# Four small tiles placed behind the accumulators, and VectorE's order in an expert's first pair

## The edit

The tiles pr, pr_sum, pr_rec and tick are declared behind o_acc and no longer between g_lo and w_lo. For every expert but the first, the three weighing additions of the expert before stand behind the low parts of C21 and C22 in VectorE's order, and no longer in front of them.

```diff
--- before.py
+++ after.py
@@ -83,10 +83,6 @@
         att.close()
         g_hi = sb("g_hi", [P, RING, NB], F32R)
         g_lo = sb("g_lo", [P, RING, NB], F32R)
-        pr = sb("pr", [P, T // P, E])
-        pr_sum = sb("pr_sum", [P, T // P])
-        pr_rec = sb("pr_rec", [P, T // P])
-        tick = sb("tick", [P, 4])
 
         att = ExitStack()
         asb("early_lows", [P, FIRST, UNIT])
@@ -122,6 +118,10 @@
         combos = asb("combos", [P, 4, 2, NB])
         att.close()
         o_acc = sb("o_acc", [P, T // P, DM])
+        pr = sb("pr", [P, T // P, E])
+        pr_sum = sb("pr_sum", [P, T // P])
+        pr_rec = sb("pr_rec", [P, T // P])
+        tick = sb("tick", [P, 4])
 
         ps = ctx.enter_context(nc.psum_tensor("ps", [P, 8, 512], F32))
         TB, SLB, SDB, OUTB = 0, 2, 4, 6
@@ -878,10 +878,10 @@
                 low_relu(first + C11, h1, first + C11 + 1)
                 if q == 0:
                     end1()
-                elif p == 0:
-                    weigh(e - 1, BLOCKS - 1)
                 low_relu(first + C21, h0, first + C21 + 1)
                 low_relu(first + C22, kept(SUM_C22), first + C22 + 1)
+                if q and p == 0:
+                    weigh(e - 1, BLOCKS - 1)
 
             def last_tiles(e):
                 for f in range(FT2):
```

## The program it belongs to

```python
h = x @ w_in                                  # 512 -> 2048
x = (h * sigmoid(h)) @ w_out                  # 2048 -> 512
p = domain_probs / (domain_probs.sum(-1, keepdims=True) + 1e-09)
for e in range(4):
    h = np.maximum(x @ w1[e], 0.0)            # 512 -> 1024
    out += p[:, e:e + 1] * (h @ w2[e])        # 1024 -> 512
```

## Where the time went without the edit

| what | value |
|---|---|
| median of three runs | 655.13 us (652.37 to 657.44) |
| the profiled execution: its own time / its span | 657.15 us / 655.4 us |
| TensorE busy (PE) | 642.4 us, 98% of the span |
| VectorE / ScalarE / GpSimd busy | 181.5 / 223.0 / 270.2 us |
| granted TensorE clock, mean | 0.995 |
| TensorE busy, 60 to 250 us | 190.0 of 190.0 us |
| TensorE busy, 300 to 600 us | 298.9 of 300.0 us |
| TensorE waits at L999 for VectorE's g_lo (L846) | 1.3 us in 4 waits, the longest 0.4 us |

### Profiler output for the unedited kernel

One profiled execution on the slowest core, in us unless ns is written; L12 is line 12 of the kernel. 1 busy time (PEld: TensorE's weight loads), 2 busy tenths in 40 slices (PEclk: granted clock), 3 DMA queues, 4 the chain that ended last, 5 costly groups with the idle time before them and its releaser, 6 DMA issues.

```text
span 655.4 us, 10913 instructions
## 1 busy us (share of the span) xinstructions
PE 642.4 (98%) x4545; PEld 592.5 (90%) x4545; DVE 181.5 (28%) x332; ACT 223.0 (34%) x456; POOL 270.2 (41%) x218
## 2 busy tenths in 40 slices
PE   8989999999999999999999999999999999999997
PEld 6768999999999999989989899899888899899896
DVE  6756311111111111322231322321332321322311
ACT  4557644232214443532114332123332123332110
POOL 4797686000006377661009761009661018661000
PEclk9979999999999999999999999999999999999999
DMA  8784334100000012021001320002320003200111
GB/s 277 190 228 122 125 102 143 50 1 1 0 1 1 0 45 86 19 71 41 1 0 65 103 69 23 0 1 68 125 65 1 0 2 97 96 1 0 49 49 48
DMA packets 11240, 38.76 MB, mean 59 GB/s; under 512 B 1536, under 2 KB 1536, under 8 KB 11200
## 3 DMA queue, kind: packets, MB, share of 16 engines
q1 hardware_dynamic: 11200, 38.19, 18.7%
HBM read 35.83 MB, written 2.36 MB: 58 GB/s over the span
## 4 chain that ended last, share of the span: by engine, by line
PE 91%; POOL 3%; issue 2%; DVE 2%; DMA 1%; ACT 1%; SPq 0%; POOLq 0%; DVEq 0%; ACTq 0%
PE ps L999 56%; PE ps L1012 15%; PE ps L1058 15%; DVE o_acc L863 1%; PE ps L984 1%; DMA w_raw<-w 1%; PE ps L991 1%; POOL v L378 1%; PE ps L909 1%; PE ps L912 1%; PE ps L950 1%; ACT w_hi L505 0%; POOL w_lo L411 0%; DVE g_lo L846 0%; PE ps L957 0%
## 5 line engine op out<-in xcount | busy, mean ns | idle before, releaser
L411 POOL TENSOR_TENSOR w_lo<-w_raw,w_hi 128x1024 fp32r<-128x1024 f32 (+2 forms) x60 | 116.8, 1955 | 149.3 <-ACT w_hi L505 149.1
L999 PE MATMUL ps<-w_hi,g_hi 128*128 128x512 f32 x288 | 113.4, 394 | 0.0
L999 PE MATMUL ps<-w_hi,g_lo 128*128 128x512 f32 x288 | 113.3, 393 | 0.0
L999 PE MATMUL ps<-w_lo,g_hi 128*128 128x512 f32 x288 | 113.2, 393 | 0.0
L643 ACT ACTIVATE g_hi<-ps 128x384 fp32r<-128x384 f32 x80 | 38.2, 489 | 138.2 <-PE ps L999 123.8
L846 DVE SCALAR_TENSOR_TENSOR g_lo<-ps,g_hi 128x384 fp32r<-128x384 f32 x80 | 43.4, 555 | 111.1 <-ACT g_hi L643 111.1
L816 DVE TENSOR_TENSOR g_lo<-ps,g_hi 128x384 fp32r<-128x384 f32 x48 | 26.7, 557 | 165.3 <-ACT ps L620 165.3
L411 POOL TENSOR_TENSOR w_lo<-xr,w_hi 128x1024 fp32r<-128x1024 f32 (+1 forms) x17 | 40.4, 2374 | 72.7 <-ACT w_hi L505 72.7
L505 ACT ACTIVATE xr<-ps 128x384 f32<-128x384 f32 x56 | 27.5, 491 | 116.0 <-PE ps L999 108.3
L999 PE MATMUL ps<-x_hi,w_hi 128*128 128x384 f32 x192 | 65.1, 339 | 1.3 <-DVE g_lo L846 1.3
L999 PEld LDWEIGHTS ps<-w_hi,g_lo 128*128 128x128 f32 x288 | 54.1, 188 | 12.7
(11 more groups left out here) (110 smaller groups left out, 1041.2 us busy)
## 6 DMA issues: line engine op xcount, KB each, us to landing
w_raw<-w SPq DMA_DIRECT2D x48, 512.0 KB, 3.4
qk_raw<-qk SPq DMA_DIRECT2D x8, 579.0 KB, 6.5
v_win<-vw SPq DMA_DIRECT2D x16, 216.0 KB, 4.7
v_raw<-vr SPq DMA_DIRECT2D x8, 288.0 KB
out<-o_acc SPq DMA_DIRECT2D x9, 256.0 KB, 2.0
pr<-probs SPq DMA_DIRECT2D x1, 18.0 KB, 3.3
```

What stands on the lines that cost most here:

```text
L411: return pool.tensor_tensor(dst, raw, hi.bitcast(F32), ALU.subtract)
L999: ins = pe.matmul(dst, w, x, start=(start and n == 0), stop=(stop and n == len(pairs) - 1), skip_group_check=True)
```

## Forecast, written ahead of the run

TensorE was taken to bound the kernel, busy 642.4 of 655.4 us. From 655.1 us, 0 us for the moved tiles and about 1.0 us off for VectorE's order gave 654.1 us, range 651.0 to 656.8.

## Measured

Change in run time: -0.6%.

The kernel after the change takes 649.88 us (median of 12 runs, 648.93 to 653.30) beside 654.61 us for the kernel before (12 runs, 651.82 to 657.44). The ratio is 0.994, with a 95% interval of 0.992 to 0.996: 4.7 us less by the medians, 2.6 to 5.2 by the interval.

The account below looks back on a forecast made before the run.

Parts of the forecast that it names:

- the comparison within the profile of before: TensorE's wide matmuls, w_lo against w_hi: 393 and 394 ns, 335 and 339 ns, so w_lo's place costs nothing, 0 us.
- The term: The half of the change that moves the small tiles and so w_lo's start: 0 us.
- The order's term: First pair of experts 1 to 3: additions behind C21's low part remove nearly all of TensorE's 0.36 us wait, about 1.0 us.
- The slower side: TensorE's reads collide with ScalarE's and GpSimd's writes: 10 ns on 864 wide matmuls, 8.6 us, 663.7 us; over 1% slower 0.04.

## Review

### Why the prediction was wrong

**The main cause.** Of the time that the change saves behind 70 us (3.3 us by the traces), 2.7 us come from the place of w_lo and 0.65 us from VectorE's order. Before the change w_lo stood 320 bytes off the grid of the other TensorE operands, and in the dense layer, which TensorE fills without a gap, twelve matmuls took 2.10 us; with the four tiles moved alone they take 2.08 us, and the layer shortens from 190.90 to 189.28 us. With the whole memory shifted by 320 bytes, so that w_lo is on its old address and the others move with it, the layer stays at 189.28 us. With both weight tiles 320 bytes off and x and g in place it takes 192.92 us. So in the dense layer the price lies in the distance between a weight load's tile and the moving data's tile. The other 1.06 us of the place stand in the experts, and there this rule does not explain them. With the tiles moved, a triple of 512-wide matmuls falls from 694 to 688 ns (288 of them, 1.8 us less), one of 384-wide matmuls whose two operands both lie in the place of the weights rises from 520 to 527 ns (160 of them, 1.1 us more), and the other products give about 0.4 us. With both weight tiles 320 bytes off, so that every wide matmul has its operands that far apart, the wide triple takes 688 ns all the same.

**The step that failed** was the comparison within the profile of before: "a 512-wide matmul takes 393 ns with w_lo and 394 with w_hi, a 384-wide one 335 and 339; the tile that does not begin at a multiple of 512 bytes costs nothing beside the one that does". It compared each matmul's own duration by the weight tile that it reads (the 512-wide ones read it as moving data, the 384-wide ones as weights). But matmuls are pipelined and a weight load runs under another matmul, so the delay need not show in the matmul that uses the slow tile. The 3 to 4 ns by which the matmuls with w_hi were longer than those with w_lo (338 and 339 against 335) went with it and were read as no cost; in the dense layer all three kinds have 334 ns after the change. The pace itself stood in the profile, 2.10 us for twelve or 174.8 ns each, but nothing in that profile showed the 173.3 ns that the same matmuls take with the tiles alike. Nor does w_hi begin at a multiple of 512 bytes, as the comparison had it: in the built program it begins 128 bytes past one, and w_lo stood 320 bytes further on, not the 232 that the prediction counted, because each start is rounded up to 32 bytes. The term was set to 0 us and is 2.7.

**The order's term** had the right mechanism and was mis-sized: 1.0 us was forecast and 0.65 came, with VectorE's order changed alone. The sum took about 0.5 us for VectorE's low part and nothing for the hand-overs; it takes 0.57 us, with 0.02 us between the end of the high part and its start and 0.04 us between its end and TensorE's start. High and low part together are longer than the six matmuls that cover them. So of 0.36 us of idle time in each of three experts, 0.22 went and about 0.13 is left. That the additions, moved later, would hold nothing up was right: they end at 369.7 us in the profile after, the output product of C11 that needs them starts at 374.7 us, and no wait for them shows.

**The slower side** of the prediction (wide matmuls 10 ns longer each, because TensorE's reads at new addresses collide with the writes of other engines) had it right that addresses can matter to TensorE, and the sign wrong: a wide matmul became 2 ns shorter in the mean by the distance of starts (694 to 688 ns for three). Nothing speaks for the other engines' writes in it: after the change every group of twelve in the dense layer takes 2.08 us, whatever ScalarE and GpSimd write meanwhile.

**The size of the whole.** The medians differ by 4.7 us, the traces behind 70 us by 3.3, which is inside the interval of the ratio. The other 1.4 us are not explained by anything behind 70 us. Seven of the 12 runs of after had a mean granted clock of 0.999 or more, and only seven of 29 timed runs of before. Among those the medians are 649.4 and 652.8 us: 3.4 us apart. So the rest may well be the luck of how long the lower clock level was granted in the runs that were drawn; that is not shown, for runs of before at 0.999 or more still spread from 651.7 to 655.2 us. Whether the attention's small tiles, which moved with w_lo, also gained something there was not tried and stays open.

### What to carry to other kernels

Where TensorE runs without gaps, the places of its operand tiles are worth a trial: put small odd-sized tiles behind them all, so that the stationary and the moving tiles stand at the same distance from a multiple of 256 bytes. In the 384-wide products of the dense layer that was worth 0.85% of a fully busy stage, and the worst distance would have cost 2.3%. It is no rule for every product: one kind of 384-wide product in the experts became 1.3% slower by it (520 to 527 ns for three matmuls). Read TensorE's rate from the distance of starts over a group, not from one matmul's duration, and do not split the durations by operand to find which tile is slow. When something is to leave the critical path, work out what becomes the longest chain behind it before counting the whole gap.

### What the hardware showed that was not expected

- In the dense layer the pace of back-to-back 384-wide matmuls, with one weight load in three from the displaced tile, depends on the distance of the operands' addresses by up to 2.3%, with a period of 256 bytes: 2,080 ns for twelve at distance 0 and 256, 2,098 at 64 and 320, 2,128 at 160 and 416. The curve is not monotonic, and it repeats within 2 ns.
- The common start is of no account. In the built program the first tile begins 128 bytes past a multiple of 512, and 448 past one with a pad of 320 bytes ahead of all tiles; both kernels have 189.28 us in the dense layer. No tile has to begin at a multiple of 512 or 256 bytes; what counts there is the distance between tiles.
- The Trainium skill, page "TensorE: Matmul & The Clock Gate", section "Step-by-step: what each phase is for", gives TensorE two independent read ports, one for the moving operand and one for weight loads, and the page "SBUF — State Buffer", section "SBUF: two separate sides", says that TensorE never waits on anyone. These runs do not contradict that other engines leave TensorE alone, but its own two streams are not free of each other: 2.08 against 2.12 us for the same twelve matmuls, by their tiles' distance alone. What in the memory or the engine does it, and whether a load meets the data of its own matmul or of the one before, no run here tells.
- Not every kind of product gained. In the experts' products whose moving operand lies itself in the place of the weights, three matmuls went from 520 to 527 ns when w_lo came to stand like w_hi, while three 512-wide ones went from 694 to 688 ns and stayed there with both weight tiles 320 bytes off. That is why the tiles give back only 0.68 us in the stretch of the first three experts; its cause stays open.
